# The last pair's x written straight into the even chunk's buffer, the first FFN three steps earlier, the weights' product stored as one 32-bit piece

## What was changed

1. x of the last pair of a batch: ScalarE and VectorE write the hi and lo parts of the even chunk straight into xy[0] (eight smaller pieces in the place of four); the DMA from x_hl and s_xd are gone. Tokens are dealt to chunks so that a chunk is every second group of 32 in the main part. GpSimd now makes the lo part of pairs 0 and 1 of each batch (eight pairs; before, the even pairs from the second batch on, six).
2. FILL0 goes from step 61 to 58; the shares of the weights' product and the steps of the weight pieces are moved to fit, and STEPS falls from 172 to 169.
3. The weights' product is copied by ScalarE alone as one 32-bit piece into w_c, a place of its own, and stored; ScalarE, VectorE and GpSimd split it into hi and lo when it has been loaded again in the last stage. The wait of ScalarE for its stores goes from the first fill activation to a wait of GpSimd at the chunk's fifth block.

```diff
-FILL0 = LEAD + 52
+FILL0 = LEAD + 49
-PRODUCT_SHARE = [1] + [2] * 15 + [0, 1, 0, 1, 0, 2, 2, 2, 2] * 3 + [0, 1, 0, 1, 0, 1]
+PRODUCT_SHARE = [1] + [2] * 15 + [0, 1, 0, 1, 1, 2, 2, 2, 2] * 3
-PIECE_STEPS = [17, 19, 21, 23, 26, 28, 30, 32, 57, 58, 59, 60, 62, 63, 65, 66]
+PIECE_STEPS = [30, 31, 33, 34, 40, 41, 43, 44, 53, 54, 55, 56, 58, 59, 60, 62]
 def by_pool(n):
-    return n >= PAIRS and n % 2 == 0
+    return n % PAIRS < 2
+def direct(n):
+    return n % PAIRS == PAIRS - 1
+def pieces_of(n):
+    return X_PARTS * (2 if direct(n) else 1)
-    wc = nc.dram_tensor("wc", (P, 2, FT, PC), F32, kind="Internal").ap()
+    wc = nc.dram_tensor("wc", (P, FT, PC), F32, kind="Internal").ap()
+        def chunks_of(n, part):
+            if direct(n):
+                return xy[0][:, part, PAIRS - 1, :], x_parts(n % 2)[part][:, CH:]
...
             def store_x(n):
-                if kt == PAIRS - 1:
-                    if b >= 1:
-                        sp.wait_ge(s_h, FT * 2 * b)
-                    sp.dma_start(xy[0][:, :, kt, :].bitcast(F32), x_hl[:, n % 2, :, 0:CH].bitcast(F32)).then_inc(s_xd, 16)
+                if direct(n):
+                    sp.dma_start(xs[2 * b, :, :, kt, :], xy[0][:, :, kt, :].bitcast(F32)).then_inc(s_xs[n % 2], 16)
+                    sp.dma_start(xs[2 * b + 1, :, :, kt, :], x_hl[:, n % 2, :, CH:].bitcast(F32)).then_inc(s_xs[n % 2], 16)
+                    return
...
-                if fill(s + 7) is not None and fill(s + 7)[1] == 0:
-                    load_interleaved(fill(s + 7)[0])
+                if fill(s + 6) is not None and fill(s + 6)[1] == 0:
+                    load_interleaved(fill(s + 6)[0])
...
                 if (kind, x, a) == ("h", 0, KD - 1) and ck % 2 == 0:
-                    pe.wait_ge(s_xd, 16 * (ck // 2) + 16)
+                    pe.wait_ge(s_xl, x_made(PAIRS * (ck // 2 + 1))[0])
...
             def product_hi(i):
-                copy(w_c_part(i, 0), product_bank(i)).then_inc(s_wph, 1)
+                copy(w_c[:, i % 2, :], product_bank(i)).then_inc(s_wpc, 1)
...
                 for ck, f in hidden_late(s - 1):
-                    if (ck, f) == (0, 0):
-                        for m in range(2):
-                            act.wait_ge(s_wc_out[m], 16 * FT // 2)
                     negative_of(ck, f, fbank(f))
...
                # VectorE, in the steps
-                i = product_made(s - 2)
-                if i is not None:
-                    dve.wait_ge(s_wph, i + 1)
-                    sub(w_c_part(i, 1), product_bank(i), w_c_part(i, 0)).then_inc(s_wpl, 1)
...
             # last stage: ScalarE, VectorE and GpSimd
+            def w_c_hi(i):
+                act.wait_ge(s_wc_in[i // 4], 16)
+                copy(w_b[:, 0, SLOTS // 2 + i, :], raw_b[:, 1, SLOTS // 2 + i, :]).then_inc(s_wch, 1)
+            def w_c_lo(i):
+                dve.wait_ge(s_wch, i + 1)
+                sub(w_b[:, 1, SLOTS // 2 + i, :], raw_b[:, 1, SLOTS // 2 + i, :], w_b[:, 0, SLOTS // 2 + i, :]).then_inc(s_wcl[1], 1)
...
                     if m % 4 == 3:
                         if p == 0:
-                            pe.wait_ge(s_wc_in[m // 4], 16)
+                            for by in range(2):
+                                pe.wait_ge(s_wcl[by], 2 * (m // 4 + 1))
```

More of the change, by code:

```diff
@@ L108 @@
 PRODUCT_FROM = LEAD
-PRODUCT_SHARE = [1] + [2] * 15 + [0, 1, 0, 1, 0, 2, 2, 2, 2] * 3 + [0, 1, 0, 1, 0, 1]
+PRODUCT_SHARE = [1] + [2] * 15 + [0, 1, 0, 1, 1, 2, 2, 2, 2] * 3
 PRODUCT_STEPS = [PRODUCT_FROM + at for at, n in enumerate(PRODUCT_SHARE) for part in range(n)]
-PIECE_STEPS = [17, 19, 21, 23, 26, 28, 30, 32, 57, 58, 59, 60, 62, 63, 65, 66]
-RAW_STEPS = [0, 0, 0, 0, 23, 23, 32, 32]
-UP_STEP = 16
+PIECE_STEPS = [30, 31, 33, 34, 40, 41, 43, 44, 53, 54, 55, 56, 58, 59, 60, 62]
+RAW_STEPS = [0, 0, 0, 0, 20, 23, 31, 33]
+UP_STEPS = [24, 34]
 def piece_order():
@@ L210, in by_pool, with x_hi_made @@
 def by_pool(n):
-    return n >= PAIRS and n % 2 == 0
+    return n % PAIRS < 2
[3 more added lines that the diff above has]
+    return X_PARTS * (2 if direct(n) else 1)
+def x_hi_made(n):
+    return sum(pieces_of(i) for i in range(n))
 def x_made(n):
-    by = sum(by_pool(i) for i in range(n))
-    return X_PARTS * (n - by), by
+    return sum(pieces_of(i) for i in range(n) if not by_pool(i)), sum(by_pool(i) for i in range(n))
 def tile_at(s, lag=0):
@@ L276, in load_step @@
 def load_step(k):
-    return UP_STEP if k < FT else product_end(frees(k)) + 2
+    return UP_STEPS[k // 4] if k < FT else product_end(frees(k)) + 2
 def build(nc, q, k, v, tau, alpha, weights, out):
@@ L302, in build @@
         xy = [sb("xy_0", [2, KD, CH], F32R), None]
+        with ExitStack() as place:
+            sb("ahead_of_w_c", [2 * FT * CH - 2 * PC], F32, place)
+            w_c = sb("w_c", [2, PC], F32, place)
         g = sb("g", [2, FT, CH], F32R)
@@ L371, in build @@
         s_o2_in = [sem(f"last_weight_piece_loaded_{i}") for i in range(FT)]
-        s_w3_in = [sem(f"third_weight_pieces_loaded_{i}") for i in range(FT)]
+        s_w3_in = [sem(f"third_weight_piece_loaded_{i}") for i in range(2 * FT)]
         s_b_in = [sem(f"second_half_piece_loaded_{i}") for i in range(SLOTS)]
@@ L393, in build @@
         s_wc_in = [sem(f"w_c_loaded_{i}") for i in range(2)]
-        s_wph = sem("w_c_hi_made")
-        s_wpl = sem("w_c_lo_made")
+        s_wpc = sem("w3_product_copied")
+        s_wch = sem("w_c_hi_made")
+        s_wcl = [sem(f"w_c_lo_made_{i}") for i in range(2)]
         s_s_in = [sem(f"weight_group_loaded_{i}") for i in range(GROUPS)]
@@ L419, in values_out @@
         def values_out(y, h):
-            o = psum[h * DH:(h + 1) * DH, 4 + y, 0:2 * (MAIN + 1) * SQ].rearrange("p (a c) -> p a c", a=2)
+            o = psum[h * DH:(h + 1) * DH, 4 + y, 0:2 * (MAIN + 1) * SQ].rearrange("p (t a i) -> p a t i", a=2, i=SQ)
             if y == h:
                 return o
-            return o[:, :, SQ:] if y else o[:, :, 0:MAIN * SQ]
+            return o[:, :, 1:, :] if y else o[:, :, 0:MAIN, :]
         def values_in(y, h, kt):
             at = h * MAIN * SQ if y == h else h * (MAIN + 1) * SQ
-            return zbuf[:, y:QD:2, kt, at:at + (MAIN + (y == h)) * SQ]
+            return zbuf[:, y:QD:2, kt, at:at + (MAIN + (y == h)) * SQ].rearrange("p a (t i) -> p a t i", i=SQ)
         def fbank(n):
@@ L464, in x_parts @@
             return [x_hl[:, par, 0, :], x_hl[:, par, 1, :], x_raw[:, :]]
-        def x_rest(par, h):
-            rows = slice(h * DH, (h + 1) * DH)
[L469 to L478, removed]
@@ L480, in x_piece, with x_half @@
-        def x_piece(n, part):
-            return x_rest(n % 2, part // 2) if part % 2 else x_half(n % 2, part // 2)
+        def chunks_of(n, part):
+            if direct(n):
+                return xy[0][:, part, PAIRS - 1, :], x_parts(n % 2)[part][:, CH:]
+            both = x_parts(n % 2)[part].rearrange("p (c t) -> p c t", c=2)
+            return [both]
+        def x_half(x, y):
+            if len(x.shape) == 2:
+                return x[:, 0:2 * P].rearrange("p (u y i) -> p u y i", y=2, i=SQ)[:, :, y, :]
+            return x[:, :, 0:2 * P].rearrange("p c (u y i) -> p c u y i", y=2, i=SQ)[:, :, :, y, :]
@@ new lines, in x_src, with rest_src @@
+        def x_src(n, y, c):
+            src = psum[:, 4 + y, 2 * y * SQ:2 * (y + MAIN) * SQ]
+            if direct(n):
+                return src[:, c * P:(c + 1) * P].rearrange("p (u i) -> p u i", i=SQ)
+            return src.rearrange("p (c u i) -> p c u i", c=2, i=SQ)
+        def rest_src(n, h, c):
+            src = psum[h * DH:(h + 1) * DH, 4 + h, 2 * (1 - h) * MAIN * SQ:2 * ((1 - h) * MAIN + 1) * SQ]
+            if direct(n):
+                return src[:, c * SQ:(c + 1) * SQ]
+            return src.rearrange("p (c i) -> p c i", c=2)
@@ new lines, in rest_dst, with x_piece @@
+        def rest_dst(x, h):
+            rows = slice(h * DH, (h + 1) * DH)
+            return x[rows, 2 * P:] if len(x.shape) == 2 else x[rows, :, 2 * P:]
+        def x_piece(n, piece):
+            y, left = divmod(piece, pieces_of(n) // 2)
+            rest, c = divmod(left, 2 if direct(n) else 1)
+            parts = [chunks_of(n, 0)[c], chunks_of(n, 1)[c]]
+            if not direct(n):
+                parts.append(x_raw[:, :].rearrange("p (c t) -> p c t", c=2))
+            if rest:
+                return [rest_dst(x, y) for x in parts], rest_src(n, y, c)
+            return [x_half(x, y) for x in parts], x_src(n, y, c)
@@ L566, in load_last, with load_third @@
                 sp.dma_start(raw_a[:, 0, jt, :], weights[jt]).then_inc(s_o2_in[jt], 16)
[L568 to L571, removed]
+            def load_third(i, h):
+                part, slot = third_place(i, h)
+                sp.dma_start(raw_a[:, part, slot, :], weights[FT + 2 * i + h]).then_inc(s_w3_in[2 * i + h], 16)
             def load_b_piece(slot):
@@ L576, in store_product @@
             def store_product(i):
-                sp.wait_ge(s_wpl, i + 1)
```

(89 more changed lines are left out.)

10 lines of the change are left out of this document (removed).

## What the kernel has to compute

```python
# q, k, v: (4, 8, 576, 64)
scores = q @ k.T / 8
thresh = max(scores, -1) - tau
scores = where(scores >= thresh, scores, -1e9)
attn = exp(scores - max(scores)) / (sum + 1e-9)
x = (attn @ v) -> (2304, 512)              # heads side by side
h = x @ w_in                               # 512 -> 2048
x = (max(h, 0) + alpha * min(h, 0)) @ w_out  # 2048 -> 512
a, b = x @ w1, x @ w2                      # 512 -> 1024 each
out = (a * b @ w3) @ w_out2                # -> (2304, 512)
```

## Where the time went without the edit

| | |
|---|---|
| median of 3 runs | 1010.79 us (1007.1 to 1011.51) |
| profiled execution: its own time | 1010.67 us |
| its span in the trace | 1008.8 us |
| TensorE (PE) busy | 962.7 us, 95% of the span |
| VectorE (DVE) busy | 651.2 us, 65% |
| ScalarE (ACT) busy | 408.9 us, 41% |
| GpSimd (POOL) busy | 491.6 us, 49% |
| first and last start of a matmul of the fill (L788, hidden layer) | 151.5 and 442.4 us |
| PE idle until DMA xy<-x_hl was done (L788) | 7.5 us in 3 waits, longest 3.6 |
| PE idle until DMA zbuf<-ybuf was done (L750) | 6.8 us in 6 waits, longest 2.2 |

### Profiler output for the unedited kernel

One profiled execution on the slowest core, in us unless ns is written; L12 is line 12 of the kernel. 1 busy time (PEld: TensorE's weight loads), 2 busy tenths in 40 slices (PEclk: granted clock), 3 DMA queues, 4 the chain that ended last, 5 costly groups with the idle time before them and its releaser, 6 DMA issues.

```text
span 1008.8 us, 18114 instructions
## 1 busy us (share of the span) xinstructions
PE 962.7 (95%) x6592; PEld 856.1 (85%) x6592; DVE 651.2 (65%) x1624; ACT 408.9 (41%) x958; POOL 491.6 (49%) x586
## 2 busy tenths in 40 slices
PE   5989978999899999999999999999999999999998
PEld 3545546878788878879999999999999999999998
DVE  5999996989798989922343232423855647647544
ACT  4766665666475757534323232322411213112110
POOL 2776676867485758333434333333632524416322
PEclk9999989999899999999999999999999999999999
DMA  9589896877678784868162222222140200200001
GB/s 334 161 249 291 261 279 185 229 205 214 200 207 243 183 266 120 237 165 310 44 232 114 94 95 95 94 95 94 64 175 1 95 1 6 89 1 25 24 1 47
DMA packets 57016, 146.94 MB, mean 146 GB/s; under 512 B 8544, under 2 KB 24928, under 8 KB 54880
## 3 DMA queue, kind: packets, MB, share of 16 engines
q1 hardware_dynamic: 45936, 113.35, 35.3%
q10 hardware_dynamic: 10992, 32.45, 11.4%
HBM read 74.33 MB, written 27.79 MB: 101 GB/s over the span
## 4 chain that ended last, share of the span: by engine, by line
PE 69%; DVE 14%; DMA 7%; SPq 4%; issue 3%; POOL 1%; ACT 1%; ACTq 0%; POOLq 0%
PE psum L884 18%; PE psum L843 12%; PE psum L896 10%; PE psum L828 10%; PE psum L788 10%; PE psum L750 5%; DVE nmx L1157 4%; SPq L556 4%; DVE e_ring L1170 4%; PE psum L731 4%; DMA zbuf<-ybuf 3%; DMA xy<-x_hl 1%; DMA k_raw<-k 1%; DVE g_raw L1202 1%; DVE thr L1162 1%
## 5 line engine op out<-in xcount | busy, mean ns | idle before, releaser
L1377 POOL TENSOR_TENSOR g<-g_raw,g 128x288 fp32r<-128x288 f32 x160 | 133.2, 844 | 208.9 <-ACT g L1032 192.1
L1406 POOL TENSOR_SCALAR e_ring<-e_ring,rden,uni 128x576 f32<-128x576 f32 x144 | 118.5, 823 | 72.7 <-DVE rden L1181 66.0
L731 PE MATMUL psum<-ks,qs 128*128 128x288 f32 x640 | 123.8, 321 | 19.5 <-DVE e_ring L1170 10.4
L731 PEld LDWEIGHTS psum<-ks,qs 128*128 128x128 f32 x640 | 96.3, 194 | 49.3 <-DVE e_ring L1170 27.7
L986 ACT ACTIVATE e_ring<-psum,nmx 128x576 f32<-128x576 f32 x144 | 106.7, 741 | 61.0 <-DVE nmx L1157 60.2
L1028 ACT ACTIVATE g_raw<-psum 128x288 f32<-128x288 f32 x128 | 52.6, 411 | 185.2 <-PE psum L828 156.4
L1157 DVE TENSOR_REDUCE nmx<-psum 128x1 f32<-128x576 f32 x144 | 108.6, 754 | 27.0 <-PE psum L731 26.4
L1202 DVE SCALAR_TENSOR_TENSOR g_raw<-g_raw,beta_sb,psum 128x288 f32<-128x288 f32 x128 | 65.0, 511 | 90.5 <-ACT g_raw L1028 90.0
L1170 DVE SCALAR_TENSOR_TENSOR e_ring<-psum,thr,e_ring 128x576 f32<-128x576 f32 x144 | 115.3, 801 | 7.4 <-ACT e_ring L986 6.9
L750 PE MATMUL psum<-zbuf,vs 128*64 128x320 f32 (+1 forms) x640 | 106.8, 429 | 7.2 <-DMA zbuf<-ybuf 6.8
L1189 DVE STREAM_TRANSPOSE ybuf<-e_ring 128x576 f32<-128x576 f32 x144 | 110.6, 768 | 0.2
(11 more groups left out here) (89 smaller groups left out, 1361.4 us busy)
## 6 DMA issues: line engine op xcount, KB each, us to landing
zbuf<-ybuf SPq DMA_DIRECT2D x96, 180.0 KB, 4.0
zbuf<-ybuf SPq DMA_DIRECT2D x96, 144.0 KB, 4.0
xy<-xs SPq DMA_DIRECT2D x12, 1152.0 KB, 5.6
raw_a<-weights SPq DMA_DIRECT2D x49, 256.0 KB, 7.2
q_raw<-q ACTq DMA_DIRECT2D x16, 576.0 KB, 6.3
xs<-x_hl SPq DMA_DIRECT2D x32, 288.0 KB, 5.3
k_raw<-k ACTq DMA_DIRECT2D x15, 576.0 KB, 8.2
zbuf<-ybuf ACTq DMA_DIRECT2D x32, 180.0 KB, 5.2
```

The lines of the kernel that those rows point to most:

```text
L731: last = mm(dst, qs[:, par, at:at + P], ks[:, par, part, h, cols], start=(m == 0), stop=(m == 2 * len(terms) - 1))
L1377: sub = lambda out_, a, hi: nc.gpsimd.tensor_tensor(out_, a, hi.bitcast(F32), ALU.subtract)
L1406: nc.gpsimd.tensor_scalar(e, e, rden[:, i:i + 1], uni[:, i:i + 1], ALU.mult, ALU.add)\
```

## A guess before measuring

VectorE was taken to bound the stretch before the fill, TensorE nearly the fill, with DMA waits at two places; 7 + 3 + 4.5 + 4 - 2, about 16 us, gave 995 us, range 988 to 1004.

## Timing with the edit

Faster: a run takes 0.64% less time than it did.

| | before | changed |
|---|---|---|
| median of 12 runs | 1010.38 us | 1004.89 us (998.84 to 1009.45) |
| ratio, 95% interval | | 0.9936 (0.9912 to 0.9961) |
| profiled execution, its span | 1010.67 us, 1008.8 | 1000.88 us, 998.7 |
| TensorE (PE) busy | 962.7 us | 958.6 us |
| VectorE (DVE) busy | 651.2 us | 647.2 us |

The change makes the kernel about 6.5 us faster (1010.38 x 0.0064), where 15 were forecast. The profiled execution of the changed kernel is one of its quicker ones, so the two traces lie 10.1 us apart and their differences must be read with that in mind. A second series of 12 runs gave 0.9959 (0.9936 to 0.9982).

The account below looks back on a forecast made before the run.

Parts of the forecast that it names:

- 2 us of charges: Last stage and activations: the split of the product and longer waits for activations were charged 2 us in all.
- VectorE's relief before the fill: From about 20 to 151 us: VectorE sheds product remainders (5.3 us) and some x work (2 us), gaining 7 us.
- The earlier fill: Fill start: three steps saved behind the tiles, 4.5 us, costing about 0.5 us each where they land, 3 us net.
- The wait for the product's store: As the fill begins: a DMA wait of 7.91 us on the chain falls away, gaining 4 to 5 us.
- the waits for the moved x: In the fill: these waits cost TensorE 7.5 us, of which 4 us were counted as gained.
- The strongest way to the other side: Late x, GpSimd delaying tiles, late split: 9, 6 and 4 us lost, gains before the fill halved; slower had chance 0.03.

## Looking back

### Why the prediction missed

The forecast was 995 us, about 15 us faster; measured were 1004.9 us, 6.5 faster. The direction and the gains inside the fill (the stage in which the first FFN is interleaved with the attention) were right. The main cause of the shortfall is that two of the counted gains turned into new waits. Relieving VectorE before the fill, counted at 7 us, gained nothing there, because a transfer's latency then set the pace: with the product in one piece alone the fill began at 151.5 us, as before. Starting the fill three steps earlier, counted as 3 us gained, cost some 5 us net, because it took time from two other transfers. The terms of about 16 us, less 7, less 8, and with 3.5 us more than counted inside the fill and none of the 2 us of charges seen apart from these waits, come to the measured 6.5. Undoing the earlier start alone gives 999.9 us; giving the three transfers (the moves of the tiles, the stores of y, the load of a weight piece) their time gives 986.9 us, with the fill at 59.

**VectorE's relief before the fill, counted at 7 us: the step that failed.** VectorE was busy 49.79 of 50 us there, and I took its saved work for saved time. The work did fall: its busy time up to the first fill matmul was 5.7 us less (137.4 against 131.7, with the fill left at step 61). But next to it stood waits of TensorE for the transfers that bring the transposed tiles from ybuf to zbuf, 5.1 us up to 141 us, longest 2.2, so a transfer was already ending some steps. The tiles of a pair are moved, and four steps later the values' matmuls (attention times v) read them. That distance is counted in steps; shorter steps make it shorter in us, while a move takes the same time (4.2 to 4.3 us median to landing in either kernel, 8.7 at most in the changed one, and SyncE issues six of eight one after the other). TensorE stops there in order, and VectorE behind it for want of scores, 10.9 us in place of 2.7.

With the product in one piece as the only change, VectorE had 5.3 us less to do, TensorE's waits for the moves grew from 5.1 to 8.8 us, and the first fill matmul stayed at 151.5 us. With all of VectorE's relief and the fill left at step 61 it was at 153.4 us. With one step more between move and use as well it was at 145.3, the DMA engines then being busier (0.91 against 0.85), which excludes their throughput as the bound; the waits for the moves fell from 9.7 to 2.5 us, and the kernel from 999.9 to 995.0 us. Part of the 8.1 us at the landmark is work that the later values put behind it, and the granted clock rose from 0.93 to 0.99 up to the fill, a part of the gain that no run separates. With the fifth step in both kernels, the relief and the steps moved with it were worth 3.2 us at the landmark (148.5 against 145.3), give or take the 1.9 us by which equal schedules differed there. Even then it is less than half of what was counted.

The Trainium skill, in DMA: Bandwidth & Descriptors, section Anatomy of one DMA, puts a transfer issued from GpSimd at about 2 us fixed plus its bytes over 436 GB/s. The moves here are issued by SyncE and ScalarE, which that sum doesn't cover; taken over all the same, it would be an estimate of 2.4 us for 180 KB. The trace has a median of 4.3 us for these moves amid the traffic of other queues, and the measurement decides.

**The earlier fill, counted at 3 us gained: wrong in the changed kernel, right in sign without its waits.** At step 58 the chunks fall otherwise among the nine steps of a pair, and the first steps of a chunk carry 4, 6 and 5 groups of matmuls in place of 3, 2 and 3. The third hidden block of a chunk reuses the buffer from which the fourth block of the output y of the chunk before was stored; that store had three steps in place of five, and ScalarE, then VectorE and TensorE, stood at it (8.6 us in 4 waits in the fill, against 3.7 in 2 with the fill at 61). A fourth buffer cut that to 0.2 us and the kernel to 997.0 us (0.9852). The end of the fill also came three steps closer to the last attention pair, and the first weight pieces of the next half were not there when ScalarE reached them: 3.6 us, and the two chunks behind the fill took 55.7 in place of 52.3 us. Splitting the first of those pieces three blocks later, and the second one later, brought 52.2 us and the kernel to 999.3 (0.9882). Both together gave 0.9858, so the single gains don't simply add. With both and the values one step later, moving the fill from step 62 to 59 brought 4.5 us (991.3 to 986.9), by its interval not to be told from the 3 counted. The prediction charged 2 us in all for longer waits; it named late activations without asking which buffers and loads had their distance in steps.

**The wait for the product's store and the waits for the moved x, counted at 4.5 and 4 us: right, and more.** The product in one piece alone shortened the fill from 310.9 to 306.8 us, about as counted. The last pair's x written directly, alone, shortened it to 300.3, over twice what was counted, though the fill then began 4 us later, which stays unexplained. The two together, at step 61, gave 298.9, 12 us in place of 8.5. The direct pieces, ready one step before their use, didn't hold TensorE.

**The strongest way to the other side, 1014 us,** had a late x of the last pair and a late split of the product in the last stage. Neither shows: TensorE has no recorded wait for xy, and from the second half of the FFN to the end the kernel takes 494.2 us against 494.1. Whether GpSimd's added work delayed tiles was not taken apart.

**The range, 988 to 1004,** left no room for two terms to turn round at once, by 7 and 8 us. The changed kernel's own runs spread over 10 us, from 998.84 with a granted clock of 0.997 to 1009.45 with 0.986, and the profiled execution, 1000.88 us, lies low among them. The traces therefore account for 10.1 us of difference where the ratio has 6.5; the rest is this spread, in the waits' places and the clock's dips.

### What to carry to other kernels

When an engine is relieved in a pipeline of numbered steps, every distance that is counted in steps shrinks in microseconds, and the transfers inside it don't: before counting the saved work, list each load, move and store with its distance in steps, and compare it with its landing time at the new step length. A small recorded wait (here 5.1 us of TensorE for one transfer, beside a VectorE busy 49.79 of 50 us) can name the next bound. A shift of one stage against another changes the distance of every buffer's reuse, so check the last user and the next writer of each buffer at the new phase.

### What the runs showed of the hardware

The granted clock of TensorE was reduced where the schedule left it light. In the windows of 125 to 150 and 150 to 175 us the kernel before, with its fill at step 61, shows 0.86 and 0.93 of full speed, which means part of the time at 1.2 instead of 2.4 GHz:

```profile
125.00:150.00 25.00, 17.76 (x90) 10.80 (x88) 24.86 (x72) 17.00 (x38) 18.19 (x24) 0.86 0.97 286
150.00:175.00 25.00, 20.55 (x126) 15.72 (x123) 16.91 (x49) 14.03 (x34) 15.32 (x19) 0.93 0.62 184
```

Two kernels that differ by the start of the fill alone show it more sharply. Both have a fourth buffer, the later split of the weight pieces and the values one step later. With the fill at 59, first fill matmul at 134.1 us, there is full speed in both windows; with it at 62, first fill matmul at 143.7 us, the first window has 0.73 (here in this order, two lines and one):

```profile
125.00:150.00 25.00, 19.46 (x128) 15.01 (x125) 24.57 (x77) 19.34 (x49) 23.64 (x28) 1.00 0.96 273
150.00:175.00 25.00, 25.00 (x178) 21.30 (x177) 23.02 (x68) 17.48 (x42) 20.57 (x27) 1.00 0.73 203
...
125.00:150.00 25.00, 18.68 (x91) 13.17 (x92) 22.90 (x72) 16.68 (x40) 23.38 (x28) 0.73 0.86 255
```

Between the end of the product and the fill come steps with tiles alone, in which TensorE has less to do; in the window it did 91 matmuls with the fill at 62 and 128 with it at 59. The reduced clock then also covered the first fill matmuls, whose longest took 609 ns with the fill at 62 and 407 with it at 59, of a median of 295. That part of the earlier start's gain comes from the clock is likely; it wasn't measured by itself.
